# Attention with the turned probabilities as the stationary operand, divided per token tile and transposed afterwards

### What is the reference?

```python
def _attn_ref(q, k, v, n_global, n_local):
    scores = scale * np.matmul(q, k.transpose(0, 1, 3, 2))
    ...
    scores = np.where(keep, scores + bias, -1000000000.0)
    scores = scores - np.max(scores, axis=-1, keepdims=True)
    a = np.exp(scores)
    a = a / (np.sum(a, axis=-1, keepdims=True) + 1e-09)
    return np.matmul(a, v).astype(np.float32)

def _moe_ref(x, w_gate, w1, w2):          # 8 experts, D 512, F 1024, 1536 tokens
    ...                                   # P: gate probabilities, normalised 8 times
    for e in range(E):
        h = np.maximum(x @ w1[e], 0.0)
        out += P[:, e:e + 1] * (h @ w2[e])

def reference(**kwargs):
    attn_out = _attn_ref(**attn_kwargs)
    x = attn_out.transpose(0, 2, 1, 3).reshape(B * S, H * D)
    x = _moe_ref(x=x, **moe_kwargs)
    return _moe2_ref(x=x, **moe2_kwargs)  # 4 more experts, given probabilities
```

### What does the change do?

The division of the probabilities is taken out of the units: they are transposed undivided. The product with the values has its operands exchanged: the transposed probabilities (128 x 128) are loaded as weights and the values (64 columns a head) are moved, which leaves x with tokens on the partitions. After a tile's four units VectorE divides all 8 heads by their sums in one operation and writes to SBUF, TensorE transposes the tile back in 4 transposes into the same PSUM tile, and the split into two parts follows. A tile's transposes stand in the middle of the next slot's expert matmuls; at a tile's first unit the next unit's scores and transposes are put ahead of the product with the values. In the first tile of a sequence all 128 rows of the global part are now multiplied, of which 112 were cleared at the start.

```diff
-        def normalise(dve, u):
-            W = width(u // PAIRS % TILES)
-            dve.wait_ge(exp_done, 2 * u + 2)
-            sm = sums[:, u % 2, :]
-            dve.tensor_scalar(sm, sm, EPS, None, ALU.add).then_inc(norm_step, 1)
-            dve.wait_ge(norm_step, 2 * u + 1)
-            dve.reciprocal(sm, sm).then_inc(norm_step, 1)
-            dve.wait_ge(norm_step, 2 * u + 2)
-            for par in range(2):
-                pr = p_sb[probs_of(u)][:, par, 0:W]
-                dve.tensor_scalar(pr, pr, sums[:, u % 2, par:par + 1], None, ALU.mult).then_inc(norm_done, 1)
+        def keep_tile(dve, tile):
+            dve.wait_ge(exp_done, 2 * PAIRS * (tile + 1))
+            sm = sums[:, tile % 2, :]
+            dve.tensor_scalar(sm, sm, EPS, None, ALU.add).then_inc(share_step, 1)
+            dve.wait_ge(share_step, 2 * tile + 1)
+            dve.reciprocal(sm, sm).then_inc(share_step, 1)
+            dve.wait_ge(share_step, 2 * tile + 2)
+            dve.wait_ge(pv_done, PAIRS * (tile + 1))
+            dve.tensor_tensor(x_sb.rearrange("p (h d) -> p h d", h=HEADS), x_rows.rearrange("p (h d) -> p h d", h=HEADS),
+                              sm.unsqueeze(2).to_broadcast([P, HEADS, HD]), ALU.mult).then_inc(x_kept, 1)
...
         def x_high(act, tile):
-            act.wait_ge(pv_done, PAIRS * (tile + 1))
+            act.wait_ge(x_turned, tile + 1)
...
         def turn(pe, u):
-            pe.wait_ge(norm_done, 2 * (u + 1))
+            pe.wait_ge(exp_done, 2 * (u + 1))
...
             pe.wait_ge(turn_copied, u + 1)
-            for c in range(2):
-                n = GLOBALS if tile % TILES == 0 and c == 0 else P
-                for par in range(2):
+            if u < 2:
+                pe.wait_ge(tails_clear, 2)
+            for par in range(2):
+                head = slice((2 * hp + par) * HD, (2 * hp + par + 1) * HD)
+                for c in range(2):
                     h = 2 * i + par
-                    mm = pe.matmul(x_ps[par * HD:(par + 1) * HD, hp, :],
-                                   v_sb[s % 2][0:n, c, h * HD:(h + 1) * HD], pt_sb[u % 2][0:n, c, par, :],
+                    mm = pe.matmul(x_rows[:, head], pt_sb[u % 2][:, c, par, :], v_sb[s % 2][:, c, h * HD:(h + 1) * HD],
                                    start=(c == 0), stop=(c == 1))
             mm.then_inc(pv_done, 1)
+        def turn_tile(pe, tile):
+            pe.wait_ge(x_kept, tile + 1)
+            for c in range(KC):
+                mm = pe.transpose(x_ps[:, c, :], x_sb[:, c * P:(c + 1) * P], ident[:, :])
+            mm.then_inc(x_turned, 1)
...
+        def lead_tensor(pe):
             for u in range(LEAD_UNITS + 2):
+                scores(pe, u + 2)
+                if u > PAIRS and u % PAIRS == 1:
+                    turn_tile(pe, u // PAIRS - 1)
+                turn(pe, u)
                 if 0 < u <= LEAD_UNITS:
+                    weigh_values(pe, u - 1)
+        def lead_scalar(act):
+            for u in range(LEAD_UNITS + 2):
+                begin_scalar(act, u)
+                if u > PAIRS and u % PAIRS == 1:
+                    x_high(act, u // PAIRS - 1)
+                first_expert_scalar(act, u)
...
+        def attention_tensor():
             def step(u):
+                def run(pe):
+                    if (u - 1) % PAIRS == 0:
+                        begin_tensor(pe, u)
+                        weigh_values(pe, u - 1)
+                    else:
+                        weigh_values(pe, u - 1)
+                        if u < ALL_UNITS:
+                            begin_tensor(pe, u)
+                return run
```

More of the change, by code:

```diff
@@ L167, in fused_attention_moe @@
         exp_done = sem("exp_done")
-        norm_step = sem("norm_step")
-        norm_done = sem("norm_done")
+        share_step = sem("share_step")
+        x_kept = sem("x_kept")
+        x_turned = sem("x_turned")
+        tails_clear = sem("tails_clear")
         turn_done = sem("turn_done")
@@ L212, in fused_attention_moe @@
         x2_done = sem("x2_done")
-        neg_max = sb("neg_max", [P, 2, 2])
-        sums = sb("sums", [P, 2, 2])
+        neg_max = sb("neg_max", [P, 3, 2])
+        sums = sb("sums", [P, 2, HEADS])
         acc = [sb("acc0", [P, NT, D])]
@@ L518, in bias_and_max @@
                 dve.tensor_tensor_reduce(p, s, bias, -1.0 / INV_SCALE, BIG, ALU.add, ALU.min,
-                                         neg_max[:, u % 2, par:par + 1]).then_inc(biased, 1)
-        def normalise(dve, u):
-            W = width(u // PAIRS % TILES)
-            dve.wait_ge(exp_done, 2 * u + 2)
-            sm = sums[:, u % 2, :]
-            dve.tensor_scalar(sm, sm, EPS, None, ALU.add).then_inc(norm_step, 1)
-            dve.wait_ge(norm_step, 2 * u + 1)
-            dve.reciprocal(sm, sm).then_inc(norm_step, 1)
-            dve.wait_ge(norm_step, 2 * u + 2)
-            for par in range(2):
-                pr = p_sb[probs_of(u)][:, par, 0:W]
-                dve.tensor_scalar(pr, pr, sums[:, u % 2, par:par + 1], None, ALU.mult).then_inc(norm_done, 1)
+                                         neg_max[:, u % 3, par:par + 1]).then_inc(biased, 1)
+        x_rows = x_ps[:, :, :].rearrange("p a b -> p (a b)")
+        x_sb = work[:, 0:2, :].rearrange("p a b -> p (a b)")[:, 0:D]
+        def keep_tile(dve, tile):
[8 more added lines that the diff above has]
+                              sm.unsqueeze(2).to_broadcast([P, HEADS, HD]), ALU.mult).then_inc(x_kept, 1)
         def x_low(dve, tile):
@@ L546, in begin_vector, with sum_of @@
                 bias_and_max(dve, u + 2)
-            if u + 1 < ALL_UNITS:
-                normalise(dve, u + 1)
         def finish_vector(dve, u):
             if u % PAIRS == PAIRS - 1:
-                x_low(dve, u // PAIRS)
+                keep_tile(dve, u // PAIRS)
+        def sum_of(u, par):
+            h = 2 * (u % PAIRS) + par
+            return sums[:, u // PAIRS % 2, h:h + 1]
         def exponentials(act, u):
@@ L560, in exponentials @@
                 p = p_sb[probs_of(u)][:, par, 0:W]
-                act.activation(p, p, ACT.Exp, bias=neg_max[:, u % 2, par:par + 1],
-                               scale=-1.0, accum_out=sums[:, u % 2, par:par + 1]).then_inc(exp_done, 1)
+                act.activation(p, p, ACT.Exp, bias=neg_max[:, u % 3, par:par + 1],
+                               scale=-1.0, accum_out=sum_of(u, par)).then_inc(exp_done, 1)
         def copy_turned(act, u):
             act.wait_ge(turn_done, u + 1)
+            if u < 2:
+                act.wait_ge(tails_clear, 2)
             if u >= 2:
@@ L586, in begin_scalar @@
                 exponentials(act, u + 2)
-        def finish_scalar(act, u):
-            if u % PAIRS == PAIRS - 1:
-                x_high(act, u // PAIRS)
         def scores(pe, u):
@@ L646, in begin_tensor @@
             turn(pe, u)
-        def lead(eng, begin, finish, between=None):
+        def lead_tensor(pe):
             for u in range(LEAD_UNITS + 2):
-                begin(eng, u)
+                scores(pe, u + 2)
+                if u > PAIRS and u % PAIRS == 1:
+                    turn_tile(pe, u // PAIRS - 1)
+                turn(pe, u)
                 if 0 < u <= LEAD_UNITS:
[L656 to L660, removed]
-            def step(u):
-                def run(eng):
-                    finish(eng, u - 1)
+                    weigh_values(pe, u - 1)
@@ new lines, in lead_scalar, with lead_vector @@
+        def lead_scalar(act):
[4 more added lines that the diff above has]
+                first_expert_scalar(act, u)
+        def lead_vector(dve):
+            for u in range(LEAD_UNITS + 2):
+                begin_vector(dve, u)
+                if 0 < u <= LEAD_UNITS:
+                    finish_vector(dve, u - 1)
+                if u > PAIRS and u % PAIRS == 1:
+                    x_low(dve, u // PAIRS - 1)
+                other_masks(dve, u)
@@ new lines, in fused_attention_moe @@
+        FIRST_STEP = LEAD_UNITS + 2
+        def attention_tensor():
+            def step(u):
+                def run(pe):
[7 more added lines that the diff above has]
+                return run
+            slots = {u - FIRST_STEP: [step(u)] for u in range(FIRST_STEP, ALL_UNITS + 1)}
+            slots[0].insert(0, lambda pe: weigh_values(pe, LEAD_UNITS))
+            return slots
@@ L665, in run, with attention_between, attention_scalar, step @@
+        def attention_between():
+            def run(tile):
+                return lambda pe: turn_tile(pe, tile)
+            return {PAIRS * (tile + 1) - FIRST_STEP + 1: [run(tile)]
+                    for tile in range(LEAD_UNITS // PAIRS, BATCH * TILES)}
+        def attention_scalar():
+            def step(u):
+                def run(act):
                     if u < ALL_UNITS:
-                        begin(eng, u)
-                return run
-            first = LEAD_UNITS + 2
-            slots = {u - first: [step(u)] for u in range(first, ALL_UNITS + 1)}
```

(41 more changed lines are left out.)

### Where does the old version spend its time?

How to read it: one execution, slowest core, us unless ns; L and a number is a source line. 1 busy time by engine, 2 the same in 40 slices (tenths; PEclk the granted TensorE clock), 3 DMA queues, 4 the chain that set the end, 5 groups by cost and what they waited for, 6 DMA issues and landing times.

```text
span 1636.7 us, 24923 instructions
## 1 busy us (share of the span) xinstructions
PE 1615.9 (99%) x8423; PEld 1434.1 (88%) x8423; DVE 1048.8 (64%) x1717; ACT 677.6 (41%) x1371; POOL 759.1 (46%) x475
## 2 busy tenths in 40 slices
PE   6999999999999999999999999999999999999999
PEld 4787778998898899899899899889889989989988
DVE  7777677566566456876556556678655668655653
ACT  4655423344344344344334334435434434433432
POOL 3334205346455455554544634645544454454461
PEclk8999999999999999999999999999999999999999
DMA  5543301221221212212122122122121213212211
GB/s 161 149 120 120 111 1 53 77 78 51 77 71 57 77 59 70 74 55 78 53 76 77 51 77 77 51 77 73 57 78 52 77 53 112 81 53 77 77 52 39
DMA packets 70926, 121.13 MB, mean 74 GB/s; under 512 B 5824, under 2 KB 18112, under 8 KB 70848
## 3 DMA queue, kind: packets, MB, share of 16 engines
q1 hardware_dynamic: 69760, 118.02, 22.5%
q10 hardware_dynamic: 1088, 2.10, 0.5%
HBM read 116.96 MB, written 3.15 MB: 73 GB/s over the span
## 4 chain that ended last, share of the span: by engine, by line
PE 94%; DVE 4%; issue 0%; ACT 0%; DMA 0%; DVEq 0%; SPq 0%
PE y_ps L904 11%; PE y_ps L903 11%; PE h_ps L902 11%; PE y_ps L902 11%; PE h_ps L903 11%; PE h_ps L904 11%; PE x_ps L903 4%; PE x_ps L904 4%; PE x_ps L902 4%; PE pt_ps L904 2%; PE s_ps L904 2%; PE pt_ps L903 2%; PE s_ps L903 2%; PE pt_ps L902 2%; PE s_ps L902 2%; PE x_ps L638 1%
## 5 line engine op out<-in xcount | busy, mean ns | idle before, releaser
L1311 POOL TENSOR_TENSOR w_lo<-stage,w_hi 128x1024 fp32r<-128x1024 f32 x88 | 223.3, 2559 | 422.4 <-ACT w_hi L1306 422.4
L1292 POOL TENSOR_TENSOR w_ops<-stage,w_ops 128x512 fp32r<-128x512 f32 x176 | 264.9, 1515 | 308.1 <-ACT w_ops L1287 308.1
L1662 DVE SCALAR_TENSOR_TENSOR hh_lo<-work,hh_hi 128x384 fp32r<-128x384 f32 x264 | 280.0, 1061 | 72.2 <-ACT hh_hi L1590 37.8
L904 PE MATMUL y_ps<-w_hi,hh_lo 128*128 128x512 f32 x704 | 276.3, 392 | 0.0
L903 PE MATMUL y_ps<-w_lo,hh_hi 128*128 128x512 f32 x704 | 275.7, 392 | 0.0
L902 PE MATMUL y_ps<-w_hi,hh_hi 128*128 128x512 f32 x704 | 274.5, 390 | 0.0
L1558 ACT ACTIVATE work<-h_ps 128x384 f32<-128x384 f32 x88 | 43.3, 492 | 484.9 <-PE h_ps L904 484.9
L902 PE MATMUL h_ps<-x_sums,w_ops 128*128 128x384 f32 x528 | 176.7, 335 | 0.0
L903 PE MATMUL h_ps<-x_sums,w_ops 128*128 128x384 f32 x528 | 176.7, 335 | 0.0
L904 PE MATMUL h_ps<-x_sums,w_ops 128*128 128x384 f32 x528 | 176.5, 334 | 0.0
L1683 DVE SCALAR_TENSOR_TENSOR acc<-y_ps,gate,acc 128x512 f32<-128x512 f32 x112 | 84.0, 750 | 116.1 <-PE y_ps L904 115.5
(11 more groups left out here) (221 smaller groups left out, 3609.2 us busy)
## 6 DMA issues: line engine op xcount, KB each, us to landing
stage<-moe_w SPq DMA_DIRECT2D x88, 1024.0 KB, 5.0
v_sb<-v_windows SPq DMA_DIRECT2D x24, 256.0 KB, 3.3
k_raw<-k_twice SPq DMA_DIRECT2D x24, 256.0 KB, 2.9
k_sb<-k_windows SPq DMA_DIRECT2D x12, 256.0 KB, 2.8
q_raw<-q_twice SPq DMA_DIRECT2D x24, 128.0 KB, 3.2
result<-acc SPq DMA_DIRECT2D x12, 256.0 KB, 2.0
stage<-moe_w SPq DMA_DIRECT2D x4, 512.0 KB, 5.5
stage<-moe_w ACTq DMA_DIRECT2D x4, 512.0 KB, 4.5
```

The costliest lines, as they stand in the source:

```text
L904: return pe.matmul(dst, w_lo, m_hi, start=False, stop=last, skip_group_check=adds_on)
L1292: pool.tensor_tensor(w1_op(i, 1), RAW_OPS[i], w1_op(i, 0).bitcast(F32), ALU.subtract).then_inc(ops_done, 1)
L1311: pool.tensor_tensor(lo, raw, hi.bitcast(F32), ALU.subtract).then_inc(w2_done, 1)
L1662: dve.scalar_tensor_tensor(quarter(hh_lo, g, f, side), source, 0.0, quarter(hh_hi, g, f, side).bitcast(F32), ALU.max, ALU.subtract).then_i ...
```

### How long did it take before?

| what | before |
|---|---|
| median time, us | 1637.09 |
| profiled execution: time, span, us | 1638.6, 1636.7 |
| TensorE busy | 1615.9 us, 99% of the span |
| VectorE busy | 1048.8 us, 64% |
| ScalarE busy | 677.6 us, 41% |
| chain that ended last | TensorE 94%, VectorE 4% |
| TensorE busy from 10 to 50 us (lead) | 28.97 of 40 us |
| TensorE busy from 150 to 205 us (first expert with attention) | 55.00 of 55 us |
| granted TensorE clock, 20 to 30 us, and from 40 us on | 0.66, 1.00 |

### What did the forecast say?

It took TensorE, waiting for VectorE, to bound the lead up to 45 us, and TensorE itself from there on. Product 11.6, transposes 4.4, waits 1, less 5.5 in the lead: 11.5 us more, 1648 us, range 1638 to 1656.

### Faster or slower?

Run time went up by 0.59%.

The changed kernel takes 1647.77 us (median of 4 runs, 1645.54 to 1649.03) against 1637.11 us before: 10.7 us more. The ratio on record is 1.0059 with a 95% interval of 1.0047 to 1.0071, a little under the quotient of these two medians (1.0065). It is slower.

What follows compares the result with a forecast made beforehand.

Steps and rivals of the forecast that it cites:

- TensorE is the limit from 45 us on, and VectorE time saved there is worth nothing: Behind the lead: TensorE 55.00 of 55 us busy between 150 and 205 us, so work the units add lengthens the end.
- The product costs 0.29 us more a unit, 11.6 us in 40 units: Product with the values: eight instructions at 0.11 us with 128-column weights, 0.88 instead of 0.59 us a unit.
- Ten tiles of transposes add 4.4 us: Turning x back on TensorE: four transposes a tile at 0.11 us each, ten tiles, 4.4 us more.
- About 1 us of new waits at a tile's first unit: Among the dealt-out units: TensorE newly waits for x at the first unit of a tile, about 1 us more.
- The lead saves 5 to 6 us: Up to 45 us: most of 9.0 us of waits for divided probabilities goes; the longer way to x returns part.
- The strongest counter-case, wide weight loads hidden and 1636 us: Product stays at 0.59 us, only the transposes' 4.4 us come in, the lead's saving outweighs them; faster 0.13, within 0.2% 0.12.

### Why was the prediction right, and where its sum was not?

The forecast was 1648 us, slower, and the kernel took 1647.77 us. The direction held, and so did the mechanism: TensorE is the limit there, and the wider product and the transposes lengthen it by more than the lead gives back. That the sum (1637.1 and 11.5 us, 1648.6) came within 1 us is luck: its largest term was put about 7 us too high, and a lower clock, longer waits and a smaller gain in the lead made up for it.

**The main cause.** Dividing per unit was costly where it stood: without it the kernel before takes 13.3 us less (1624.99 against 1638.32 us). The change takes that gain and pays more than all of it for what it puts behind each tile of 128 tokens to get x back into place: with the exchanged product, no division and nothing behind the tile the kernel took 0.43% less than before; the changed kernel, which has all of it, took 0.59% more, a difference of 1.02%, 16.7 us (18.1 us by the medians). In the traces 6.7 us of it lie in the lead, the two tiles ahead of the first expert (34.5 to 41.2 us), and 10.2 us in the stretch of the first expert, from its first matmul to the next phase (222.2 to 232.4 us). The order of TensorE's work at a tile's first unit, which the change also alters, is in this difference. The exchanged product by itself adds 3.9 us (1642.19 against 1638.32 us). And of the 16.7 us nearly half is no work at all, but an order, with the lower clock that follows its waits: to split x, ScalarE rounds a finished tile's x only behind two exponentials of a later unit. With the rounding moved ahead of them, and nothing else changed, the kernel took 1640.50 us, 0.11% above the kernel before instead of 0.59%, 7.9 us less.

- *TensorE is the limit from 45 us on, and VectorE time saved there is worth nothing.* Nearly right: without the division the stretch of the first expert shrank by 2.6 of 219.7 us. Two waits of TensorE for divided probabilities, 1.2 us in all, show there in the kernel before; the other 1.4 us are not assigned. The forecast left that out.
- *The product costs 0.29 us more a unit, 11.6 us in 40 units.* This is the step that failed. The new product was put well (0.88 us forecast, 0.84 us in the chain; wide weights do cost 0.105 us per instruction under so short a move). The old one was not: its row in the chain says 0.59 us, but the scores that followed it took 1.06 us and take 0.92 us behind the new one. Part of the old product's cost stood in its neighbour's row. A unit grew from 2.09 to 2.20 us, 0.11 us, and the exchange alone lengthened the stretch by 4.5 us, not 11.6. Here the Trainium skill bears on it: the page TensorEngine Tiling (Array Packing), Key Properties, says that changing the tiling mode drains TensorE. The old product used 64 columns of the array side by side with another 64, and all around it used 128, so each visit changed the mode twice. The trace is in line with that, with 0.14 us a unit in the row behind the product, but no run separates the change of mode from the narrower weights.
- *Ten tiles of transposes add 4.4 us.* Right as work: 0.44 us a tile in the chain. Whether it is also the price is open: with three of the four transposes left out the kernel took 1647.14 us, ratio 1.0051 instead of 1.0059. In its stretch 2.2 of the 3.3 us saved came back as waits for ScalarE's rounding, and the profiled execution had a lower clock behind the lead (0.70 instead of 0.83 from 40 to 50 us), which covered the rest.
- *About 1 us of new waits at a tile's first unit.* Too little: 2.5 us of waits among the expert's matmuls (5.4 less the 2.9 in the lead), and with the rounding moved ahead they went. The wait is not for the transposes. In one tile they ended at 117.7 us, the rounding began at 118.97 us, behind exponentials that stood before it in ScalarE's line. The Trainium skill's page TensorE: Matmul & The Clock Gate (Architectural detail: the array is 16× 32×32, not 1× 128×128) says that ScalarE and VectorE take instructions strictly in order; the trace agrees, in that ScalarE ran both exponentials of 0.5 us while a tile lay ready.
- *The lead saves 5 to 6 us.* It saved 4.1 us (first expert matmul at 41.2 instead of 45.3 us), as the difference of two larger numbers: 10.6 us by the division's absence (first expert matmul at 34.7 us), 6.5 us given back, mostly in two waits of 2.9 us for x, where the kernel without the division has waits of 1.1 and 0.8 us. The 9.0 us of waits that the forecast put into the lead were not all there: 7.8 us were, and 1.2 us among the expert's matmuls. And the lead's gain holds some clock: from 20 to 30 us the granted clock was 0.66 before and 1.00 without the division.
- *Not in the forecast: the clock.* Behind the wait that ends the lead the first twelve expert matmuls and the products after them ran at the lower of TensorE's two levels, 1.2 GHz: the granted clock from 40 to 50 us is 0.83, and the matmuls start 0.21 us apart instead of 0.12. With that wait and the one in mid-lead filled by matmuls that nobody reads, the granted clock was 1.00 there and the kernel took 0.24% less.

Added up by the traces, the stretch with the 40 units: product 5 (4.5 us with the product alone exchanged, 5.1 us with the division left out too), transposes 4.4, waits 2.5, lower clock 1.5 (twelve matmuls at 0.09 us and 0.4 us of products), less the 2.6 us that go with the division, is 10.8 of the 12.7 us measured; 1.9 us is not assigned. With the lead's -4.1 us that is the 8.6 us between the profiled executions; the medians differ by 10.7 us.

The strongest counter-case, wide weight loads hidden and 1636 us, did not come about: eight such instructions take 0.84 us, 0.105 us each.

### What carries over to other kernels?

Read an operation's cost from the time of the whole unit, from one fixed point to the next, with its neighbours in it; part of what an operation costs can stand in the row behind it, here 0.14 us of it. When work moves from every unit to the end of a group, follow the first result through each engine's line and ask what stands ahead of it there: an operation that others wait for belongs ahead of those whose results nobody needs yet. Before shortening one link of such a chain, see which link ends last; shortening another turns work into waiting, here 2.2 of 3.3 us.

### What did the runs show of the hardware?

The same four score instructions took 1.06 us behind a product with 64-column weights and 0.92 us behind one with 128-column weights, in the changed kernel and with the exchange alone.

The clock fell behind waits of under 3 us. In the kernel with the rounding moved ahead, TensorE waited only 1.95 us in mid-lead, and four transposes that take 0.60 us at full clock took 1.06 us soon after; the granted clock was 0.84 from 25 to 30 us and 0.82 from 30 to 35 us. Its timeline:

```profile
24.16 0.60 PE L627 MATMUL pt_ps<-ident,acc 128*128 128x128 f32 x4
26.71 1.08 PE L647 MATMUL x_ps<-v_sb,pt_sb 128*128 128x64 f32 x8 [1.95 <-issue]
27.62 1.26 PE L613 MATMUL s_ps<-k_sb,q_sb 128*128 128x256 f32 x4
28.68 1.06 PE L627 MATMUL pt_ps<-ident,p_sb 128*128 128x128 f32 x4
```

In the same execution the wait of 1.90 us that ends the lead was followed by full clock, with matmuls 0.12 us apart. What tells the two apart was not tried. Nor was the cost of such a wait the same each time: behind an equal wait of 2.87 us at the end of the lead the granted clock from 40 to 50 us was 0.83 in the changed kernel and 0.70 in the one with three transposes left out. The changed kernel's times also spread more (1645.5 to 1649.0 us, against 1636.9 to 1637.4 before), which would fit, but was not tested.
